# Routing facts carried in the scattered rows, gates made chunk by chunk, and state products left out at both ends of the attention

## The edit

The scattered rows are 395 floats wide: the 384 values, 8 logits, the sum of squares, its root and the token number. ScalarE writes the last eleven (`extras`). The table `meta`, its scatter on GpSimd and the gate computation at the end of the attention are gone; the eleven floats of each row follow it from `x_rows` to `y_rows` by a second DMA from DRAM to DRAM at each store. The gates are made in the gated stage, for the next chunk of 512 rows, by VectorE (`gate_logits`, `gates`) and ScalarE (`exponentials`). The first chunk of the attention skips the products with the empty state, whose clearing is left out, and the last chunk makes no new state; fillers stand in its place in TensorE's queue. The three passes of the attention's loop are written out. At the opening of the gated stage, rows are transposed and split by 128 columns in place of by 128 rows, without the twelve filler transposes.

```diff
+    SSQ, NRM, TOK, XW = DM + E, DM + E + 1, DM + E + 2, DM + E + 3
+    x_rows = nc.dram_tensor("x_rows", (x_sorted.shape[0], XW), F32, kind="Internal").ap()
+    y_rows = nc.dram_tensor("y_rows", (y_sorted.shape[0], XW), F32, kind="Internal").ap()
...
+        ATTENTION = ((0, 1), (1, CH // 2 - 1), (CH // 2 - 1, CH // 2))
+        def last_group(first, half):
+            return first == CH // 2 - 1 and half == 1
...
-                sp.dma_start(y_sorted[bass.ds(row, P), :], y_out[:, bass.ds(j % 2, 1), :]
+                sp.dma_start(y_rows[bass.ds(row, P), 0:DM], y_out[:, bass.ds(j % 2, 1), :]
                              .rearrange("p a d -> p (a d)")).then_inc(s_ys, 16)
+                sp.dma_start(y_rows[bass.ds(row, P), DM:XW], x_rows[bass.ds(source, P), DM:XW]).then_inc(s_ys, 16)
...
-            def gates(first, end):
-                for t in range(first, end):
-                    pool.indirect_dma_start(
-                        out=meta, out_offset=bass.IndirectOffsetOnAxis(ap=comp_u[:, t:t + 1], axis=0),
-                        in_=mt[:, t, :], in_offset=None).then_inc(s_meta, 16)
...
-            gates(0, NT)
...
-            for b in range(B):
-                act.copy(St[:, b, :, :].rearrange("p q d -> p (q d)"),
-                         KT[:, :, :].rearrange("p q s -> p (q s)")[:, 0:DM]).then_inc(s_clear, 1)
...
+            def extras(c, half):
+                act.wait_ge(s_nsq, B * (c + 1) + 1)
+                act.activation(Yb[:, half, :, NRM:NRM + 1], Yb[:, half, :, SSQ:SSQ + 1], ACT.Sqrt)
+                act.copy(Yb[:, half, :, TOK:TOK + 1], tokn[:, B * c:B * c + B].unsqueeze(2))
+                act.wait_ge(s_ch, 4 * c + 2)
+                act.copy(Yb[:, half, :, DM:SSQ], bank[7][:, E * B * c:E * B * (c + 1)]
+                         .rearrange("p (t e) -> p t e", e=E)).then_inc(s_xtra, 1)
...
+            def exponentials(c):
+                act.wait_ge(s_lm, c + 1)
+                act.activation(ec[:, :, :], zc[:, :, :], ACT.Exp).then_inc(s_ex, 1)
...
-                    if f == 4 and more:
+                    if f == 3 and more:
+                        exponentials(c + 1)
+                    if f == 5 and more:
                         roots(c + 1)
...
-                        dve.tensor_tensor(St[:, b, :, :], cut(bank[5], PAIRS, 2 * D), St[:, b, :, :],
-                                          ALU.add).then_inc(s_st, 1)
-                        dve.wait_ge(s_st, g + 1)
...
-                        dve.tensor_tensor(St[:, b, :, :], St[:, b, :, :], W128[:, :, :], ALU.mult)
-                        own_sums(g + 2)
...
+                        if start:
...
+                            dve.tensor_tensor(St[:, b, :, :], cut(bank[5], PAIRS, 2 * D), W128[:, :, :],
+                                              ALU.mult).then_inc(s_st, 1)
+                        elif not last:
+                            dve.tensor_tensor(St[:, b, :, :], cut(bank[5], PAIRS, 2 * D), St[:, b, :, :],
+                                              ALU.add).then_inc(s_st, 1)
+                            dve.wait_ge(s_st, g + 1)
+                            dve.tensor_tensor(St[:, b, :, :], St[:, b, :, :], W128[:, :, :], ALU.mult)
+                        if not last or b < B - 1:
+                            own_sums(g + 2)
...
+            def gate_logits(c):
+                n = 11 * c
+                dve.wait_ge(s_yg, 16 * c + 16)
+                dve.tensor_copy(tok_u[:, bass.ds(NT - B - B * c, B)].unsqueeze(2), YG[:, :, TOK:TOK + 1]).then_inc(s_tok, 1)
+                squares, root, t_ = YG[:, :, SSQ:SSQ + 1], YG[:, :, NRM:NRM + 1], nr[:, :].unsqueeze(2)
...
+                step(1, dve.tensor_scalar(t_, root, 1e-30, None, ALU.max))
+                step(2, dve.reciprocal(t_, t_))
+                step(3, dve.tensor_tensor(t_, t_, squares, ALU.mult))
+                step(4, dve.tensor_tensor(t_, t_, root, ALU.add))
+                step(5, dve.tensor_scalar(t_, t_, 0.5, 1e-6, ALU.mult, ALU.add))
+                step(6, dve.reciprocal(t_, t_))
+                step(7, dve.tensor_tensor(zc[:, :, :], YG[:, :, DM:SSQ], t_.to_broadcast([P, B, E]), ALU.mult))
+                step(8, dve.tensor_reduce(top_c[:, :], zc[:, :, :], AX.X, ALU.max))
+                dve.tensor_tensor(zc[:, :, :], zc[:, :, :], top_c[:, :].unsqueeze(2).to_broadcast([P, B, E]),
+                                  ALU.subtract).then_inc(s_lm, 1)
+
+            def gates(c):
...
+                dve.wait_ge(s_ex, c + 1)
+                step(9, dve.tensor_reduce(nr[:, :], ec[:, :, :], AX.X, ALU.add))
+                step(10, dve.tensor_scalar(nr[:, :], nr[:, :], 1e-9, None, ALU.add))
+                dve.reciprocal(gate[:, :], nr[:, :]).then_inc(s_gc, 1)
...
-                    if f == 3 and more:
+                    if f == 2 and more:
+                        gate_logits(c + 1)
+                    if f == 4 and more:
+                        gates(c + 1)
                         state = factors(c + 1)
...
-            for first, end in ((0, 1), (1, CH // 2)):
-                with pe.Fori(first, end) as c2:
+            for first, end in ATTENTION:
+                for c2 in range(first, end):
...
-                            pe.wait_ge(s_ch, 4 * (c - 1) + 2)
+                            pe.wait_ge(s_xtra, c)
...
-                        for q in range(PAIRS):
-                            two = slice(2 * q, 2 * q + 2)
-                            pe.matmul(bank[5][:, q * 2 * D:(q + 1) * 2 * D], pair(Kh[:, b, two, :]),
-                                      pair(Vn[:, b, two, :]), start=True, stop=True)
+                        if not last:
+                            for q in range(PAIRS):
+                                two = slice(2 * q, 2 * q + 2)
+                                pe.matmul(bank[5][:, q * 2 * D:(q + 1) * 2 * D], pair(Kh[:, b, two, :]),
+                                          pair(Vn[:, b, two, :]), start=True, stop=True)
...
+                                if last:
+                                    keep_warm(5, 4)
                                 pe.wait_ge(s_am, 2 * g + 2)
-                            pe.matmul(bank[4][:, cols], RT[:, i, q, :], St[:, b, q, :],
-                                      start=True, stop=False)
+                            if not start:
+                                pe.matmul(bank[4][:, cols], RT[:, i, q, :], St[:, b, q, :],
+                                          start=True, stop=False)
...
             wait_alone(pe, s_xl, total + 1)
-            for b in range(B):
-                norm_tile(b, FIRST_BANK[b])
-            for _ in range(12):
-                pe.transpose(bank[0][:, 0:P], ident[:, :], ident[:, :])
+            pe.wait_ge(s_yn, B)
+            for d in range(DC):
+                first_norm_tile(d)
             wait_alone(pe, s_yo, total + 1)
-            pe.wait_ge(s_fh, B)
             pe.wait_ge(s_gul, GU_SLICES)
```

More of the change, by code:

```diff
@@ L197, in attention_moe_glu_kernel @@
         QW = F1 // QUARTERS
-        FIRST_BANK = (4, 5, 6, 1)
+        FIRST_BANK = (4, 5, 6)
         s_w = sem("s_w")
@@ L246, in attention_moe_glu_kernel @@
         s_ex = sem("s_ex")
+        s_gc = sem("s_gc")
+        s_xtra = sem("s_xtra")
         s_oh = sem("s_oh")
@@ L366, in _ @@
                     load(b, b, c + 1)
-            for b in range(2):
-                sp.wait_ge(s_yt, NT - B + b + 2)
-                load(b, b, 0)
             def row_of(j):
@@ L398, in weights_of, with store @@
                 sp.sem_inc(s_go, 1)
-            def store(j):
+            def store(j, first=None):
                 row = sp.value_load(crow_i[0:1, bass.ds(j, 1)], min_val=0, max_val=NT * P)
+                source = row_of(j) if first is None else first
                 wait_alone(sp, s_yo, j + 2)
-                wait_alone(sp, s_ys, 16 * j + 32)
-                sp.dma_start(y_sorted[bass.ds(row, P), :], y_out[:, bass.ds(j % 2, 1), :]
+                wait_alone(sp, s_ys, 32 * j + 64)
+                sp.dma_start(y_rows[bass.ds(row, P), 0:DM], y_out[:, bass.ds(j % 2, 1), :]
                              .rearrange("p a d -> p (a d)")).then_inc(s_ys, 16)
+                sp.dma_start(y_rows[bass.ds(row, P), DM:XW], x_rows[bass.ds(source, P), DM:XW]).then_inc(s_ys, 16)
             def tile(j, piece):
@@ L436, in _ @@
             sp.wait_ge(s_crow, 1)
-            store(0)
+            store(0, first_row)
             with sp.Fori(2, B + E + 4) as j:
@@ L446, in _ @@
             store(total - 1)
-            wait_alone(sp, s_ys, 16 * total + 32)
+            wait_alone(sp, s_ys, 32 * total + 64)
             with sp.Fori(1, CH) as c:
-                wait_alone(sp, s_fl, DC * c + MORE)
+                wait_alone(sp, s_fl, DC * c)
                 load_chunk(c)
@@ L551, in scatter @@
                 pool.indirect_dma_start(
-                    out=x_sorted,
+                    out=x_rows,
                     out_offset=bass.IndirectOffsetOnAxis(ap=slot_u[:, half, i:i + 1], axis=0),
```

(143 more changed lines are left out.)

112 lines of the change are left out of this document (31 added, 81 removed).

## The program it belongs to

```python
# attention: 4 sequences x 8 heads x 768 tokens x 48
for t in range(S):
    cur = einsum('bhd,bhe->bhde', u[None] * kt, vt)
    y[:, :, t] = einsum('bhd,bhde->bhe', rt, state + cur)
    state = w[None, :, :, None] * state + einsum('bhd,bhe->bhde', kt, vt)
# experts: 3072 tokens x 384, 8 experts, hidden width 1024
xn = x / (norm(x) + 1e-06);  en = expert_emb / (norm(expert_emb) + 1e-06)
logits = xn @ en.T / tau
expert_idx = argmax(logits, axis=1)
probs = exp(logits - logits.max(-1));  probs /= probs.sum(-1) + 1e-09
gate_w = probs[arange(N), expert_idx]
out[mask] = gate_w[mask, None] * (relu(x[mask] @ w1[e]) @ w2[e])    # for each expert e
# gated MLP, hidden width 1536
xn = x / sqrt(mean(x * x) + 1e-06) * rms_g
g = xn @ w_gate
out = (g * sigmoid(g) * (xn @ w_val)) @ w_out
```

## The kernel as it stood

| | us |
|---|---|
| measured, median of 3 runs | 900.6 (900.1 to 900.99) |
| the profiled execution | 902.69 |
| its span in the trace | 901.1 |

### Profiler output for the unedited kernel

The page is one execution under the profiler, slowest core; times in us unless marked ns, Lnnn a source line. Parts: engine busy times, 40 slices in busy tenths (PEclk is TensorE's granted clock), DMA queues, the critical chain, the costliest instruction groups (busy, mean ns, idle before and its releaser), DMA issues.

```text
span 901.1 us, 15584 instructions
## 1 busy us (share of the span) xinstructions
PE 883.5 (98%) x5262; PEld 792.4 (88%) x5263; DVE 494.5 (55%) x984; ACT 275.7 (31%) x566; POOL 318.2 (35%) x281
## 2 busy tenths in 40 slices
PE   8999999999999999999999999999999999999996
PEld 7999999888888888888888988998898898898886
DVE  5687888754665653745447427715804833752430
ACT  3233323222322322343343133224225314421320
POOL 6678888637775453866300000010010010000001
PEclk9999999999999999999999999999999999999999
DMA  7694545254986483885310100010010010000000
GB/s 281 201 327 157 188 149 186 78 189 104 300 291 209 134 294 81 295 284 167 104 36 1 53 17 0 25 45 0 0 70 0 0 61 9 0 18 18 0 9 27
DMA packets 41263, 99.29 MB, mean 110 GB/s; under 512 B 5833, under 2 KB 23505, under 8 KB 41233
## 3 DMA queue, kind: packets, MB, share of 16 engines
q0 software_dynamic: 19184, 52.92, 17.4%
q1 hardware_dynamic: 19872, 42.84, 14.7%
q10 hardware_dynamic: 2176, 3.15, 1.0%
HBM read 82.55 MB, written 16.34 MB: 110 GB/s over the span
## 4 chain that ended last, share of the span: by engine, by line
PE 42%; issue 41%; DMA 6%; POOL 5%; DVE 3%; ACT 1%; POOLq 0%; SPq 0%; DVEq 0%; ACTq 0%
PE bank L1333 9%; PE bank L1180 5%; PE bank L1182 5%; PE bank L1181 5%; PE bank L1289 4%; PE bank L1286 3%; DMA out<-Ob,tok_u 3%; POOL meta L597 2%; PE bank L1264 2%; PE bank L1340 2%; DMA W_high<-in_moe_w 2%; PE bank L1277 2%; POOL out L621 2%; PE bank L1206 1%; PE bank L1223 1%
## 5 line engine op out<-in xcount | busy, mean ns | idle before, releaser
L621 POOL DMA_INDIRECT out<-Ob,tok_u x24 | 23.6, 984 | 434.8 <-ACT Ob L775 434.8
L1150 DVE TENSOR_TENSOR tt<-bank,hf 128x512 f32<-128x512 f32 x72 | 49.8, 691 | 197.1 <-ACT hf L759 196.4
L1180 PE MATMUL bank<-XFH,GU_high 128*128 128x512 f32 x396 | 154.0, 389 | 0.0
L1181 PE MATMUL bank<-XFL,GU_high 128*128 128x512 f32 x396 | 154.0, 389 | 0.0
L1182 PE MATMUL bank<-XFH,GU_low 128*128 128x512 f32 x396 | 154.0, 389 | 0.0
L1182 PE MATMUL bank<-WOH,HTL 128*128 128x384 f32 x288 | 96.3, 334 | 0.0
L1180 PE MATMUL bank<-WOH,HTH 128*128 128x384 f32 x288 | 96.3, 334 | 0.0
L1181 PE MATMUL bank<-WOL,HTH 128*128 128x384 f32 x288 | 96.2, 334 | 0.0
L514 POOL TENSOR_TENSOR W_low<-W_raw,W_high 128x1536 fp32r<-128x1536 f32 (+2 forms) x24 | 84.3, 3517 | 24.4 <-DMA W_high<-in_moe_w 23.3
L761 ACT CAST HTH<-hf 128x512 fp32r<-128x512 f32 x72 | 44.7, 621 | 155.5 <-DVE hf L1156 155.5
L1181 PEld LDWEIGHTS bank<-XFL,GU_high 128*128 128x128 f32 x396 | 74.3, 188 | 15.4
(11 more groups left out here) (230 smaller groups left out, 1744.1 us busy)
## 6 DMA issues: line engine op xcount, KB each, us to landing
tok<-in_rkv SPq DMA_DIRECT2D x26, 576.0 KB, 4.0
W_raw<-in_moe_w POOLq DMA_DIRECT2D x12, 768.0 KB, 13.1
W_high<-in_moe_w POOLq DMA_DIRECT2D x12, 768.0 KB, 15.0
Rt<-in_r_t SPq DMA_DIRECT2D x26, 256.0 KB, 4.4
W_raw<-in_moe_w POOLq DMA_DIRECT2D x6, 1024.0 KB, 7.7
W_high<-in_moe_w POOLq DMA_DIRECT2D x6, 1024.0 KB, 10.2
xr<-x_sorted SPq DMA_DIRECT2D x28, 192.0 KB, 5.2
y_sorted<-y_out SPq DMA_DIRECT2D x27, 192.0 KB, 4.2
```

What stands on the lines that cost most here:

```text
L621: pool.indirect_dma_start(out=out, out_offset=bass.IndirectOffsetOnAxis(ap=tok_u[:, row_tile:row_tile + 1], axis=0), in_=Ob[:, t % 2, :], ...
L1150: dve.tensor_tensor(tt[:, :], bank[f % 2][:, :], hf[:, f % 2, :], ALU.mult)\
L1180: pe.matmul(dst, lh, rh, start=first, stop=False)
L1181: pe.matmul(dst, lh, rl, start=False, stop=False)
```

## Expected

TensorE, busy for 98% of the span, was taken to set the end nearly everywhere. Gains of about 9 us and stalls of 10 us in the gated chunks nearly cancel: 901.5 us, range 893.5 to 906.

## On the chip

The kernel now needs 1.1% more time.

The changed kernel took 911.35 us (median of 4 runs, 907.2 to 912.28) against 900.8 us (900.1 to 901.74) for the kernel before: a ratio of 1.0107, 95% interval 1.0079 to 1.0135. The profiled execution took 910.86 us, with a span of 909.3 us against 901.1 us.

The account below looks back on a forecast made before the run.

Parts of the forecast that it names:

- Stalls of the gated chunks: Five gated chunks: TensorE stalls before blocks 8 and 9, about 2 us a chunk, 10 us in all.
- The block-by-block reckoning: Gated chunks: sigmoids trail, win back about 1 us a block (3.1 against TensorE's 4.1); TensorE tolerates some 3.5 us of lag.
- The first chunk's gates in the expert stage: Expert stage: no term in the forecast, which counted an Exp and about fifteen small VectorE links only in five gated chunks.
- Gains: Attention, first tile and gated opening: removed products, transposes and state updates and shorter ways give together about 9 us.
- about 6: Attention: 4.2 us from the first four groups' state products, 2 us from the last four groups' stage.
- The shorter way to the first tile: End of the attention: the shorter way to the last routing choice and to the first tile gives about 1 us.
- The opening of the gated stage: Gated stage's opening: the twelve filler transposes go, 1.3 us.
- The gates' scatter on GpSimd: Scattering of gates on GpSimd: costs nothing now, since TensorE never waits there for weights.
- The high end: Gated chunks: lags from squares, Exp and Sqrt add up without recovery, 3 us a chunk, about 906 us; chance of slower 0.40.
- The forecast's case without extra loads: Gated chunks: if Exp needs no extra table load, the kernel takes 892 us.

## Review

### Why the prediction was wrong

The prediction forecast 901.5 us and no more than 906; the kernel takes 911.35. **The main cause of the loss is the Exp between the sigmoids of the gated stage.** It needs another table than Sigmoid, so each of five chunks pays two more loads of 1.28 us on ScalarE, and TensorE stalls for what the two blocks' slack does not cover: a chunk takes 76.2 us where it took 74.0. With Sigmoid in the place of Exp and everything else as changed, the chunk took 74.0 us again and the kernel 900.34 us, 11.0 us less. This cost was forecast. Of the 9.85 us by which the forecast was too low, about 5.8 come from a cost that it had no term for, 2.7 from gains put too high by the medians, and 1.0 from the stalls.

- **Stalls of the gated chunks, put at 2 us a chunk and 10 us in all: right.** They are 2.2 us and 11 us. The block-by-block reckoning held: squares, Exp and root each delay the sigmoids, these win back about 1 us a block, and TensorE runs out of finished blocks twice a chunk, before blocks 8 and 9 (counted from 0), as forecast. That the loads do it and not VectorE's links was tried both ways: an Exp alone, put into the kernel before with the root one block later, made a chunk 75.6 us long and the kernel 908.73 us; the links without the loads cost nothing there.

- **The first chunk's gates in the expert stage: the step that failed.** The sum counted the gates only in the five gated chunks that prepare a next one. The first chunk's gates run on VectorE at the end of an expert tile, as ten small instructions (links) one behind the other, and the sum had no term for them. One of the links, an addition of four columns with both inputs in SBUF, fell under GpSimd's subtraction of the next weights and took 3.36 us in place of 0.17. VectorE's split of the gate weights ahead of it had been held in the same way, 3.18 us in place of 0.68. The next tile's work on VectorE came late, TensorE waited 4.08 us, its granted clock fell to half, which cost 1.7 us more, and that tile took 15.5 us in place of 9.6. With the links one tile later, where both instructions were free of GpSimd, they took 0.17 and 0.68 us and the kernel 907.15 us, 4.2 us less; with the Exp's loads gone as well it took 894.52 us, 5.8 us less than with them alone gone. It takes both holds to make the whole wait, by an estimate: VectorE has some 3.4 us of idle time at the end of a tile, the links need 1.9 us, and the holds add 2.5 and 3.2 us, which makes a wait of 4.2 us with both and of 1 to 2 us with either alone. The kernel before held the warning: the same split took 2.4 to 4.4 us there in nine of 18 tiles, and in one of them left 0.25 us of idle time behind it, too little for ten links.

- **Gains, put at 9 us: 6.3 us by the medians, 8 to 9 us at an equal clock, and not where they were looked for.** With both costs taken away the rest of the change gives 6.3 us (894.52 against 900.81). Of its four executions, the two whose mean granted clock was as in the kernel before (0.998 and 0.999) took 892.64 and 892.89 us and so gain 8 us; the others, at 0.993 and 0.990, took 896.15 and 898.77 us, and the last of these, which is the profiled one, ran at half clock for most of 14 us early in the attention. In the profiled executions of the changed kernel and the kernel before, the last output of the attention came only 4.0 us earlier where about 6 had been summed up for it. TensorE waits there for GpSimd's decayed keys 1.6 us in three places, where it was 1.3 us in one, and 0.6 us for VectorE's mask in the second group. The shorter way to the first tile, put at 1 us more, became a loss of 1 us: the first rows' load took 3.59 us to land in place of 2.39, for a reason that was not tried, and 3.0 us were left. The opening of the gated stage gained the 1.3 us that were forecast. What brings the sum of the profiled executions to 8.7 us is the expert stage, for which nothing had been forecast: that it comes near 9 is luck.

- **The gates' scatter on GpSimd, said to cost nothing because TensorE waits for no weights there: not borne out.** Outside the one long tile the expert stage is 4.5 us shorter (259.9 us from the first to the last split of rows, where it was 264.4). The usual tile takes 9.63 us in place of 9.68. Before, TensorE also waited 0.7 and 1.4 us for rows in two tiles and 0.4 us for the weights of one expert; it has none of these waits after the change. How much of this is due to the absent scatter, and how much to the rest of the change, was not tried.

- **Range.** The high end allowed 3 us a chunk of stalls but no second mechanism. What was missing was not a size but an event. The forecast's case without extra loads, 892 us, was measured with Sigmoid in the Exp's place: 900.34 us with the long tile in it, 894.52 us without.

### What to carry to other kernels

A function of another table set between blocks of a pipeline costs two loads, not its own 0.2 us; whether that is paid depends on the lag that the blocks already carry, which can be followed block by block from the slowest neighbours' rows and came out within 10% here. Before small VectorE work is put at the end of a tile, look at what GpSimd does there at that time: in these runs a VectorE instruction whose inputs lie in SBUF, one or two, lasted until GpSimd's subtraction ended, and what then counts is not its length but what waits behind it. An instruction that is already stretched in the profile before, as the split of the gate weights was, tells that the place is taken. Idle time that is cut at one engine shows the next one at once; sum such gains only up to the next wait, and compare the stages one by one, since a sum can come out by luck.

### What the runs showed of the hardware

**Half the clock early in the attention, for a time that varies.** The windows of the changed kernel with the first chunk's gates one tile later and Sigmoid for Exp, of the kernel before with only an Exp added, and of the kernel before (us, PE busy and instructions, granted clock, DMA share, GB/s):

```profile
23.00:37.00 14.00, 14.00 (x82) 0.51 0.55 202
```

```profile
23.00:37.00 14.00, 14.00 (x138) 1.00 0.55 190
```

```profile
23.00:37.00 14.00, 14.00 (x126) 0.88 0.59 204
```

At 0.5 the array runs at 1.2 GHz in place of 2.4; the first kernel did 82 matmuls in a stretch in which the second did 138. In the 5 us before, TensorE had been idle for 0.6 us in the first and not in the other two, of which one still shows a short fall. How long the clock stays down differs between executions of one kernel: the four of that changed kernel took 892.64 and 892.89 us at a mean granted clock of 0.998 and 0.999, 896.15 at 0.993 and 898.77 at 0.990, while 13 executions of the kernel before lay between 899.44 and 902.3 us at 0.997 to 0.999. So part of what the shorter start wins is lost again in some executions. That the idle time at the start is the reason was not tried, and the fall in the kernel before came without it.

**VectorE's slowed instruction was held, not slowed in proportion.** The addition of four columns and the split of 512 columns both ended within 0.6 us after GpSimd's instruction did (at 375.24 and 370.75 us), whatever their own length. So did two instructions of four columns with one SBUF input, a cast and a multiply-and-add by constants, in the run with Sigmoid for Exp (3.46 and 3.34 us). In these rows the one that begins second is held: in the run with the gates one tile later, a split that began 0.1 us before GpSimd's subtraction took its usual 0.68 us, and the subtraction 3.94 us in place of 3.5. Reads of PSUM with one SBUF input (the split of rows, 0.55 us at 367.66) went on at their usual pace under the same GpSimd work.
